# A Trainium2 kernel for thresholded attention and two MLPs: the sign of the scores, the engines of four small operations and the slot of the first MLP piece are changed

**Profile.** One profiled execution on the slowest core, in us unless ns is written; L12 is line 12 of the kernel. 1 busy time (PEld: TensorE's weight loads), 2 busy tenths in 40 slices (PEclk: granted clock), 3 DMA queues, 4 the chain that ended last, 5 costly groups with the idle time before them and its releaser, 6 DMA issues.

```text
span 1174.6 us, 19597 instructions
## 1 busy us (share of the span) xinstructions
PE 1111.8 (95%) x7472; PEld 1047.8 (89%) x7472; DVE 786.6 (67%) x1404; ACT 733.9 (62%) x1008; POOL 335.2 (29%) x654
## 2 busy tenths in 40 slices
PE   5768899999999999999999999999999999999998
PEld 4658889999999999999999999998998989899897
DVE  6888889887888888888887543566344444444343
ACT  5667877776777777778777422467446544654453
POOL 6765655443454544455443100000000000000000
PEclk9768999999999999999999999999999999999999
DMA  6642224223233222233232002620000000000000
GB/s 200 203 128 52 58 61 127 75 59 103 56 100 90 70 83 84 69 87 95 71 95 54 25 18 73 207 90 28 1 29 26 28 27 27 27 25 29 1 28 27
DMA packets 93949, 80.43 MB, mean 68 GB/s; under 512 B 47520, under 2 KB 79264, under 8 KB 93856
## 3 DMA queue, kind: packets, MB, share of 16 engines
q1 hardware_dynamic: 93856, 79.19, 23.3%
HBM read 65.54 MB, written 13.63 MB: 67 GB/s over the span
## 4 chain that ended last, share of the span: by engine, by line
PE 76%; DVE 13%; ACT 6%; issue 4%; POOL 1%; DMA 0%; SPq 0%; ACTq 0%; DVEq 0%
PE ps_s L697 17%; PE ps_r L590 14%; PE ps_r L611 11%; PE ps_r L720 9%; PE ps_t L477 5%; PE ps_t L460 5%; PE ps_t L720 4%; PE ps_s L447 4%; PE ps_t L611 3%; DVE pt_lo L530 2%; DVE x_pair L544 2%; DVE e_buf L517 2%; ACT pv_half_sb L505 2%; DVE neg_max L509 2%; PE ps_r L477 1%
## 5 line engine op out<-in xcount | busy, mean ns | idle before, releaser
L764 DVE COPY hidden<-ps_s 128x768 f32<-128x768 f32 x48 | 45.9, 957 | 170.5 <-PE ps_s L697 170.5
L590 PE MATMUL ps_r<-x_hi,wi_lo 128*128 128x256 f32 x544 | 158.7, 292 | 0.0
L497 ACT CAST pt_hi<-ps_t 128x640 fp32r<-128x640 f32 x144 | 100.2, 696 | 88.1 <-PE ps_t L460 85.8
L590 PE MATMUL ps_r<-x_hi,wi_hi 128*128 128x256 f32 x544 | 154.7, 284 | 0.0
L590 PE MATMUL ps_r<-x_lo,wi_hi 128*128 128x256 f32 x544 | 154.7, 284 | 0.0
L460 PE MATMUL ps_t<-ident,e_buf 128*128 128x128 f32 x720 | 122.4, 291 | 30.6 <-DVE pt_lo L530 23.3
L793 ACT ACTIVATE m_lo_raw<-m_lo_raw 128x1536 f32<-128x1536 f32 x24 | 35.8, 1493 | 168.7 <-DVE m_lo_raw L771 168.7
L611 PE MATMUL ps_r<-g_hi,wo_lo 128*128 128x256 f32 x464 | 135.4, 292 | 0.0
L460 PEld LDWEIGHTS ps_t<-ident,e_buf 128*128 128x128 f32 x720 | 88.8, 148 | 51.0 <-issue 22.1
L697 PE MATMUL ps_s<-x_hi,wi_lo 128*128 128x384 f32 x384 | 129.0, 336 | 2.4 <-DVE x_lo L753 2.4
L611 PE MATMUL ps_r<-g_hi,wo_hi 128*128 128x256 f32 x464 | 131.0, 282 | 0.0
(11 more groups left out here) (102 smaller groups left out, 3109.9 us busy)
## 6 DMA issues: line engine op xcount, KB each, us to landing
k_ll_raw<-in_k SPq DMA_DIRECT2D x64, 288.0 KB, 2.9
v_st_raw<-in_v SPq DMA_DIRECT2D x64, 160.0 KB, 3.0
wi_lo_raw<-in_moe_w_in SPq DMA_DIRECT2D x16, 512.0 KB, 4.0
wo_lo_raw<-in_moe_w_out SPq DMA_DIRECT2D x16, 512.0 KB, 4.5
q_raw<-in_q SPq DMA_DIRECT2D x32, 192.0 KB, 3.0
x_scratch<-y_acc SPq DMA_DIRECT2D x9, 512.0 KB, 3.3
x_lo_raw<-x_scratch SPq DMA_DIRECT2D x6, 768.0 KB, 4.7
out_rows<-rows_out SPq DMA_DIRECT2D x18, 256.0 KB, 2.1
```

The lines of the kernel that those rows point to most:

```text
L590: mm = pe.matmul(bank[:, part * CH:(part + 1) * CH], wi[w][:, k, f * P:(f + 1) * P], x[:, k, :], start=t == 0, stop=t == 3 * KT - 1)
```

**Starting point.**

| what | value |
|---|---|
| median of three runs | 1176.26 us |
| the profiled execution's own time | 1176.41 us |
| its span | 1174.6 us |
| TensorE busy (matmuls) | 1111.8 us, 95% |
| VectorE busy | 786.6 us, 67% |
| ScalarE busy | 733.9 us, 62% |
| GpSimd busy | 335.2 us, 29% |

**Task.**

```python
scores = scale * np.matmul(q, k.transpose(0, 1, 3, 2))
thresh = np.max(scores, axis=-1, keepdims=True) - tau
scores = np.where(scores >= thresh, scores, -1000000000.0)
scores = scores - np.max(scores, axis=-1, keepdims=True)
attn = np.exp(scores)
attn = attn / (np.sum(attn, axis=-1, keepdims=True) + 1e-09)
attn_out = np.matmul(attn, v)
x = attn_out.transpose(0, 2, 1, 3).reshape(B * S, H * D)
h = x @ w_in;  g = h * (1.0 / (1.0 + np.exp(-1.702 * h)));  x = g @ w_out
h = x @ w_in2; sp = np.where(h > 20.0, h, np.log1p(np.exp(np.minimum(h, 20.0))))
out = (h * np.tanh(sp)) @ w_out2
```

**Change tried.**

- The queries are scaled by -1/8, so the scores are negated: the maximum becomes a minimum that is already the negated maximum, and `pool_row` has two operations instead of three.
- The low halves of V of batch 0's front, and the second halves of the low weights, are made by GpSimd and not by VectorE; the casts of the weights are in later steps (8 to 37 instead of 6 to 34), their loads four steps ahead of them.
- In the front GpSimd normalises the even steps alone, ScalarE the odd ones.
- The first 256 tokens of x are rounded in four tiles, each when its two heads are summed.
- The first MLP piece is at step 19 instead of 21.
- GpSimd waits for tau ahead of its first threshold and not ahead of everything, and the first scores of a head wait for each half of K's low part on its own.

```diff
-SCALE = 1.0 / 8.0
+SCALE = -1.0 / 8.0
-READY = [GROUPS[g][4] + (6 if c == 0 else 8) for c, g in enumerate(CHUNK_GROUP)]
+READY = [GROUPS[g][4] + (4 if c == 0 else 8) for c, g in enumerate(CHUNK_GROUP)]
...
-        W_SLOT = dict(zip((6, 9, 12, 14, 16, 18, 20, 22, 24, 26, 27, 28, 30, 31, 33, 34), W_ORDER))
+        W_SLOT = dict(zip((8, 11, 14, 16, 18, 20, 22, 24, 26, 28, 30, 31, 33, 34, 36, 37), W_ORDER))
...
-        def dve_w_lo(dve, c):
...
+        def pool_w_lo(pool, c, half):
             pool.wait_ge(s["w_hi"], w_place(c))
+            hi, lo, raw = (w_half(w, c, half) for w in (*w_views(c), w_raw(c)))
+            pool.tensor_tensor(lo, raw, hi.bitcast(F32), ALU.subtract).then_inc(s[("w_lo", "w_lo_too")[half]], 1)
...
             if FIRST[u1] == n:
-                pe.wait_ge(s["k_lo"], 2 * (u1 + 1))
                 pe.wait_ge(s["q_lo"], u1 + 1)
...
             for half in range(2):
+                if FIRST[u1] == n:
+                    pe.wait_ge(s["k_lo"], 2 * u1 + half + 1)
...
-                           bias=neg_max[:, n % 4:n % 4 + 1], scale=1.0).then_inc(s["exped"], 1)
+                           bias=neg_max[:, n % 4:n % 4 + 1], scale=-1.0).then_inc(s["exped"], 1)
+
+        def normed_by_pool(n):
+
+            return n < FRONT and n % 2 == 0
...
-            dve.tensor_reduce(neg_max[:, n % 4:n % 4 + 1], scores(n), AX.XY, ALU.max,
-                              negate=True).then_inc(s["maxed"], 1)
+            dve.tensor_reduce(neg_max[:, n % 4:n % 4 + 1], scores(n), AX.XY, ALU.min).then_inc(s["maxed"], 1)
...
-            dve.scalar_tensor_tensor(out=e, in0=scores(n), scalar=thr[:, c], in1=e, op0=ALU.is_ge, op1=ALU.mult,
+            dve.scalar_tensor_tensor(out=e, in0=scores(n), scalar=neg_thr[:, c], in1=e, op0=ALU.is_le, op1=ALU.mult,
...
-            pool.tensor_scalar(thr[:, c], neg_max[:, c], tau_sb[:, :], -1.0, ALU.add, ALU.mult).then_inc(
-                s["thr_ready"], 1)
+            if n == 0:
+                pool.wait_ge(s["tau_in"], 16)
+            pool.tensor_scalar(neg_thr[:, c], neg_max[:, c], tau_sb[:, :], None, ALU.add).then_inc(s["thr_ready"], 1)
             pool.wait_ge(s["thr_ready"], n + 1)
-            pool.tensor_scalar(none_in[:, c], thr[:, c], neg_max[:, c], 0.0, ALU.add, ALU.is_gt).then_inc(
-                s["flagged"], 1)
-            pool.wait_ge(s["flagged"], n + 1)
-            pool.tensor_scalar(even_share[:, c], none_in[:, c], 1.0 / S, None, ALU.mult).then_inc(
-                s["share_ready"], 1)
+            pool.tensor_scalar(even_share[:, c], neg_max[:, c], neg_thr[:, c], 1.0 / S, ALU.is_gt,
+                               ALU.mult).then_inc(s["share_ready"], 1)
...
+        def act_x_hi_first(act, k):
+            act.wait_ge(s["pv_sum"], 2 * (k + 1))
+            act.copy(x_hi[:, k, :], x_raw[:, k, :]).then_inc(s["x_hi_done"], 1)
+
+        def dve_x_lo_first(dve, k):
+            dve.wait_ge(s["x_hi_done"], k + 1)
+            dve.tensor_tensor(x_lo[:, k, :], x_raw[:, k, :], x_hi[:, k, :].bitcast(F32),
+                              ALU.subtract).then_inc(s["x_lo_done"], 1)
...
-        X_HI = {slot - 2: c for c, slot in START_SLOT.items()}
+        X_HI = {slot - 2: c for c, slot in START_SLOT.items() if c >= 1}
+        X_HI_FIRST = {max(GROUPS[2 * k + 1][4] + 4, 0) if k < KT - 1 else GROUPS[2 * k + 1][4] + 3: k for k in range(KT)}
...
-                if FRONT <= n - 1 < N:
+                if 0 <= n - 1 < N and not normed_by_pool(n - 1):
                     act_norm(act, n - 1)
...
-                for u in V_PREP.get(n - 1, []):
-                    if u < H:
-                        dve_v_lo(dve, u)
-                if n - 1 in W_SLOT:
-                    dve_w_lo(dve, W_SLOT[n - 1])
...
-            pool.wait_ge(s["tau_in"], 16)
             for n in range(-1, N):
-                if 0 <= n - 1 < FRONT:
+                if n >= 1 and normed_by_pool(n - 1):
                     pool_norm(pool, n - 1)
                 if n >= 0:
                     pool_row(pool, n)
-                for u in K_PREP.get(n, []):
+                for u in KQ_PREP.get(n, []):
                     pool_k_lo(pool, u)
                 for u in V_PREP.get(n, []):
-                    if u >= H:
-                        pool_v_lo(pool, u)
-                if n in W_SLOT:
-                    pool_w_lo(pool, W_SLOT[n])
+                    pool_v_lo(pool, u)
+                for half in range(2):
+                    if n - half in W_SLOT:
+                        pool_w_lo(pool, W_SLOT[n - half], half)
...
-                if n < 2 * PAIRS:
-                    w_load(sp, 0, W_ORDER[n])
+                if n + 4 in W_SLOT:
+                    w_load(sp, 0, W_SLOT[n + 4])
```

More of the change, by code:

```diff
@@ L226, in thresholded_attention_two_mlps @@
         neg_max = sb("neg_max", [P, 4])
-        thr = sb("thr", [P, 4])
-        none_in = sb("none_in", [P, 4])
+        neg_thr = sb("neg_thr", [P, 4])
         row_sum = sb("row_sum", [P, 4])
@@ L239, in thresholded_attention_two_mlps @@
         names = ("tau_in x_in y_out x2_in zeroed ident_ready ready "
-                 "q_hi k_hi v_hi q_lo k_lo v_lo_first v_lo w_hi w_lo w_lo_too w2_lo "
-                 "qk_done maxed thr_ready flagged share_ready exped masked eps_ready inverted normed_first normed turned "
+                 "q_hi k_hi v_hi q_lo k_lo v_lo w_hi w_lo w_lo_too w2_lo "
+                 "qk_done maxed thr_ready share_ready exped masked eps_ready inverted normed_even normed turned "
                  "p_hi p_lo pv_done pv_half pv_sum "
@@ L371, in w_half @@
             return view[:, 2 * half:2 * half + 2, :] if c < PAIRS else view[:, half:half + 1, :]
-        def pool_w_lo(pool, c):
+        def pool_w_lo(pool, c, half):
             pool.wait_ge(s["w_hi"], w_place(c))
-            hi, lo, raw = (w_half(w, c, 0) for w in (*w_views(c), w_raw(c)))
-            pool.tensor_tensor(lo, raw, hi.bitcast(F32), ALU.subtract).then_inc(s["w_lo"], 1)
-        def dve_w_lo(dve, c):
-            dve.wait_ge(s["w_hi"], w_place(c))
-            hi, lo, raw = (w_half(w, c, 1) for w in (*w_views(c), w_raw(c)))
-            dve.tensor_tensor(lo, raw, hi.bitcast(F32), ALU.subtract).then_inc(s["w_lo_too"], 1)
+            hi, lo, raw = (w_half(w, c, half) for w in (*w_views(c), w_raw(c)))
+            pool.tensor_tensor(lo, raw, hi.bitcast(F32), ALU.subtract).then_inc(s[("w_lo", "w_lo_too")[half]], 1)
         def act_k_hi(act, u):
@@ L413, in act_v_hi @@
             act.copy(v[:, :, 0:D], v_raw[u % 2][:, :, D:P]).then_inc(s["v_hi"], 1)
[L415 to L419, removed]
         def pool_v_lo(pool, u):
@@ L425, in pool_v_lo @@
                                ALU.subtract).then_inc(s["v_lo"], 1)
-        K_PREP, Q_PREP, Q_LO, V_PREP = ({}, {}, {}, {})
+        KQ_PREP, Q_LO, V_PREP = ({}, {}, {})
         for u, first in enumerate(FIRST):
-            for table, at_ in ((K_PREP, first - 3), (Q_PREP, first - 3), (Q_LO, first - 2), (V_PREP, first + 2)):
+            for table, at_ in ((KQ_PREP, first - 3), (Q_LO, first - 2), (V_PREP, first + 2)):
                 table.setdefault(max(at_, -1), []).append(u)
@@ L452, in pe_turn @@
             if 0 in tiles:
-                if n < FRONT:
-                    pe.wait_ge(s["normed_first"], n + 1)
+                if normed_by_pool(n):
+                    pe.wait_ge(s["normed_even"], n // 2 + 1)
                 else:
-                    pe.wait_ge(s["normed"], n - FRONT + 1)
+                    pe.wait_ge(s["normed"], (n + 1) // 2 if n < FRONT else n - FRONT // 2 + 1)
                 if n >= 1:
@@ L466, in pe_pv @@
             pe.wait_ge(s["p_lo"], last + 1)
-            if u < H:
-                pe.wait_ge(s["v_lo_first"], u + 1)
-            else:
-                pe.wait_ge(s["v_lo"], u - H + 1)
+            pe.wait_ge(s["v_lo"], u + 1)
             if g >= 2:
@@ L564, in pool_norm @@
             pool.tensor_scalar(e, e, inv_sum[:, n % 4:n % 4 + 1], even_share[:, n % 4:n % 4 + 1], ALU.mult,
-                               ALU.add).then_inc(s["normed_first"], 1)
+                               ALU.add).then_inc(s["normed_even"], 1)
         def slot_of(pair):
@@ L580, in pe_half @@
                     if p == 0:
-                        pe.wait_ge(s["x_lo_done"], c + 1)
+                        pe.wait_ge(s["x_lo_done"], KT + c)
                     if c == 0:
@@ L654, in dve_y @@
                                          op1=ALU.add).then_inc(s["y_read"], 1)
+        def act_x_hi_first(act, k):
[5 more added lines that the diff above has]
+                              ALU.subtract).then_inc(s["x_lo_done"], 1)
         def act_x_hi(act, c):
[L657 to L660, removed]
+            act.wait_ge(s["x_in"], 16 * c)
             act.copy(x_hi, x_raw).then_inc(s["x_hi_done"], 1)
         def dve_x_lo(dve, c):
-            dve.wait_ge(s["x_hi_done"], c + 1)
+            dve.wait_ge(s["x_hi_done"], KT + c)
```

(7 more changed lines are left out.)

**Outcome.**

| | before | after |
|---|---|---|
| median (runs) | 1174.81 us (5) | 1164.77 us (5) |
| lowest to highest | 1172.02 to 1177.73 us | 1163.92 to 1166.63 us |
| profiled execution: its own time, span | 1176.41, 1174.6 us | 1164.77, 1163.0 us |
| TensorE, VectorE busy | 1111.8, 786.6 us | 1102.5, 774.3 us |
| ScalarE, GpSimd busy | 733.9, 335.2 us | 738.7, 315.8 us |

What follows compares the result with a forecast made beforehand. The prediction took VectorE's order of work to carry the first steps and TensorE to bound the kernel later. Its terms, 4 + 1 + 1 + 3 = 9 us, gave 1176 - 9 = 1167 us, 8 times in 10 between 1159 and 1176 us.

Steps and rivals of the forecast that it cites:

- The gain lies in the first 100 us and reaches the end: Steps 0 to about 21: what they save should reach the end nearly whole, as TensorE is the bound later.
- The low halves taken from VectorE give 4 us: First 60 us: VectorE loses 7.3 us of V's and weights' low halves; a little over half is gained, 4 us.
- Shared normalising and the shorter threshold give 1 us: First steps: the shorter threshold and the normalising shared with ScalarE give about 1 us more.
- The danger is GpSimd's work in order, with the thresholds behind the low halves: Up to step 38: masks wait for GpSimd, some 15 steps held 0.9 us each, 1184 us; slower by over 0.5%: 0.08.
- The start gives 1 us: Start, waiting for tau until 5.67 us: that wait off K's path and halves released singly give 1 us.
- Pieces two steps earlier, and the clock that rises earlier with them, give 3 us: 80 to 100 us: earlier MLP pieces and x rounded in tiles fill part of 5.8 us idle, full clock earlier: 3 us.

**Why the forecast of the time was right, and which of its terms were not.**

The kernel went from 1174.81 to 1164.77 us; the forecast was 1167 us, between 1159 and 1176, and faster. The main cause of the gain is that the low halves of V and of the weights left VectorE, whose work in order led from one mask to the next scores. With them alone put back on VectorE the changed kernel took 1171.5 us, 6.7 us more, of the 10 us gained. The changed kernel itself was not run beside these, and the median of the kernel before moved between 1174.7 and 1176.1 us from one occasion to the next, so each loss is given between the medians and between the ratios to the kernel before. The changed kernel with one part put back at a time:

| put back | median | above the changed kernel, by the medians | the same by the ratios to the kernel before | last mask later by |
|---|---|---|---|---|
| low halves of V and the weights on VectorE | 1171.50 us | 6.7 us | 5.8 us | 7.2 us |
| low halves of V alone on VectorE | 1166.95 us | 2.2 us | 3.9 us | 3.1 us |
| all normalising of the front on GpSimd | 1167.30 us | 2.5 us | 1.8 us | 2.5 us |
| first MLP piece at step 21 | 1163.24 us | -1.5 us | -2.4 us | -0.4 us |
| tau waited for first, K's low part as a whole | 1166.31 us | 1.5 us | 0.8 us | 0.75 us |

- **The gain lies in the first 100 us and reaches the end.** Right. The masks of the changed kernel led by 9.5 us at step 19 and by 11.6 us at the last step; later TensorE is as busy as before (97.79 of 100 us from 300 to 400 us, 97.36 before).
- **The low halves taken from VectorE give 4 us.** The mechanism was right and the size too small: 5.8 to 6.7 us. The trace of before could have told more: between 20 and 80 us these halves stand on its chain of waits, directly ahead of a mask, for 5.4 of their 7.3 us, and between 20 and 100 us for 6.1 us. Put back, they cost 6.0 us by step 19. The forecast also left out the halves made after 80 us; the loss grew by 1 us more, to 7.0 us, up to step 38. Which of the two kinds counts more is not settled: V's are the smaller part by the medians and the masks, the larger by the ratios.
- **Shared normalising and the shorter threshold give 1 us.** Too small. With GpSimd normalising every front step it took 1167.3 us, 1.8 to 2.5 us more. GpSimd was then busy for 18.08 of 20 us between 40 and 60 us, and its work stood for 11.8 us between 20 and 100 us on the chain of waits (the work of which each piece waited for the one before), in the changed kernel for none. What the negated scores and the shorter threshold do by themselves was not tried.
- **The danger is GpSimd's work in order, with the thresholds behind the low halves.** The danger is real, but the change avoids most of it. When the kernel before got only the move of the low halves to GpSimd, its masks waited 6.5 us for thresholds between 20 and 80 us, GpSimd's work stood on the chain for 43.0 us between 20 and 100 us, and it gained 3.3 us. In the changed kernel the same wait is 0.8 us. The shared normalising is not what keeps it short: with all of it back on GpSimd the wait was 0.5 us. The shorter threshold and the weights' later slots are left as candidates, neither tried alone. The forecast's price for this danger is also wrong in its sum: 15 steps held by 0.9 us each are 13.5 us, so a kernel of 1189.5 us and not 1184 us.
- **The start gives 1 us.** About right. With the wait for tau and the single wait for K's low part put back, the first mask came 1.55 us later and the last one 0.75 us; the whole took 0.8 to 1.5 us more.
- **Pieces two steps earlier, and the clock that rises earlier with them, give 3 us.** This step failed. With the pieces back at step 21 the kernel took 1163.24 us, no more than the changed kernel's 1164.77. The piece at step 19 made TensorE stand for 1.87 us until x was rounded, and ran its first matmuls 0.21 us apart at a granted clock of 0.50, where those at step 21 ran 0.12 us apart at 0.97. The forecast read the granted clock, 0.58 from 80 to 100 us, and the idle 5.8 us as time to be had. They were for the most part consequences of the late masks: with the pieces still at step 21 the first of them starts at 86.84 us, 9.8 us earlier than the 96.67 us of before, and the same stretch has a clock of 0.82 and TensorE busy for 18.96 of 20 us.

The sum came out near because the terms missed in both directions: 4 + 1 + 1 + 3 = 9 us was forecast, and the parts put back one at a time cost 6.7 + 2.5 + 1.5 - 1.5 = 9.2 us by the medians and 5.8 + 1.8 + 0.8 - 2.4 = 6.0 us by the ratios, beside a measured gain of 10.0. That 3 us too much for the pieces met some 4 us too little for the low halves and the normalising is luck. These parts are not independent, as the 3.3 us against 5.8 to 6.7 us for the same move shows. What is left, 1 to 4 us, belongs to that and to parts not tried singly: the sign of the scores, x rounded in tiles, and the later slots of the weights' casts and loads.

On moving such work the Trainium skill, GPSIMD Engine Reference, section 4.1 "Engine selection", says to keep elementwise work on VectorE, as GpSimd is about twice as slow with two inputs. The trace agrees for V's half in size: 0.908 us on GpSimd and 0.482 us on VectorE, 1.9 times; for a weight's half it is 1.28 against 0.68 us undisturbed, also 1.9 times. The measured time goes against the choice of engine here: the slower engine was the right one, since in the changed kernel none of its work was on the chain between 20 and 100 us.

**What to carry to other kernels.**

On an engine that works in order, look in the chain of waits for side jobs that stand directly ahead of the operation that the others wait for; they cost up to their full length there, and moving them to an engine that takes twice as long pays as long as that engine has room. Count that room first, with the small operations that others wait for (here a threshold): with GpSimd busy for about 18 of 20 us, its own work was on the chain here and part of the gain was lost. Idle time and a low clock of TensorE in a stretch bound by other engines are not yet a gain for work that is put there: it must also have its operands at that moment, or TensorE stands in its order.

**What the runs showed of the hardware.**

The VectorE operations of this kernel that have two inputs in SBUF took up to three and a half times as long when GpSimd ran a subtraction from SBUF at the same time. In the kernel before, the 128x512 half of a weight took 0.68 us at the least and 1.48 us at the most. In the experiment with the low halves on VectorE, GpSimd's timeline around the 1.29 us half that starts at 64.57 us:

```profile
64.46 2.05 POOL L392 TENSOR_TENSOR k_ll<-k_ll_raw,k_hh 128x288 fp32r<-128x288 f32 x2 [1.04 <-ACT k_hh L386]
```

K's pair took 2.05 us there. In the changed kernel a pair took 1.56 us (at 61.95 us) while VectorE ran operations on the scores in PSUM, so here both engines lost. The changed kernel pays this too, on the low half of Q, which stayed on VectorE. Its VectorE at 63.5 us, and then its GpSimd:

```profile
63.55 1.61 DVE L400 SCALAR_TENSOR_TENSOR q_st<-q_raw,q_st 64x384 fp32r<-64x384 f32 x1
```

```profile
63.46 1.28 POOL L375 TENSOR_TENSOR wi_lo<-wi_lo_raw,wi_hi 128x512 fp32r<-128x512 f32 x1
```

With Q's low half at 0.56 us undisturbed, the 1.61 us are a little under 0.56 plus 1.19, the time for which the weight's half still went on. The Trainium skill, SBUF — State Buffer, section "Who interferes with whom", states that a VectorE instruction with two SBUF inputs contends with a GpSimd instruction that reads SBUF; section "Summary: rules for kernel authors" of the same page adds that the second one to issue fully blocks until the first finishes. The trace agrees with the contention and roughly with its length: Q's low half started 0.09 us behind the weight's and ended 0.42 us after it, where a full block would leave 0.56 us. But K's pair was the first to start at 64.46 us and was stretched all the same; it is two instructions, so the ports may have changed hands between them. So part of what the weights' halves cost on VectorE is this stretching and not their place in its order. With the low halves back on VectorE, two of its halves of weights ahead of the mask of step 19 were stretched, to 1.29 and 1.03 us, so by 0.96 us of the 6.0 us lost by then; V's halves took 0.47 to 0.49 us each and were not.

The changed kernel pays more on Q than that. Three of Q's low halves ahead of step 19 took 1.50, 1.49 and 1.61 us, against 0.42, 0.42 and 0.56 us at the least for their sizes, 3.2 us in all, and they stand on its chain of waits. With the low halves back on VectorE only one was stretched, to 1.14 us. Placing the weights' halves so that they miss Q's may give some of these 3.2 us; that was not tried.
